# First-batch gates in a recurrence, MLP and expert kernel: another order of units, squares on VectorE, output stores on ScalarE

**Profiler page.** The page is one execution under the profiler, slowest core; times in us unless marked ns, Lnnn a source line. Parts: engine busy times, 40 slices in busy tenths (PEclk is TensorE's granted clock), DMA queues, the critical chain, the costliest instruction groups (busy, mean ns, idle before and its releaser), DMA issues.

```text
span 785.6 us, 13414 instructions
## 1 busy us (share of the span) xinstructions
PE 669.7 (85%) x5376; PEld 525.4 (67%) x5376; DVE 564.3 (72%) x1118; ACT 411.5 (52%) x746; POOL 0.2 (0%) x4
## 2 busy tenths in 40 slices
PE   0026636898999889999999899999999999999998
PEld 0025525776876668876876678876976888778765
DVE  4999894899998447799998368799997365441431
ACT  7503055743677664543777663534777325334564
POOL 0000000000000000000000000000000000000000
PEclk9999667999999999999999999999999999999999
DMA  8384544610019634410029733500057350000001
GB/s 322 125 235 123 122 119 85 221 41 0 1 53 230 183 101 103 162 40 1 1 81 216 191 109 73 201 0 2 1 139 187 102 122 2 1 0 1 2 22 41
DMA packets 95838, 73.87 MB, mean 94 GB/s; under 512 B 10912, under 2 KB 87968, under 8 KB 95136
## 3 DMA queue, kind: packets, MB, share of 16 engines
q1 hardware_dynamic: 95776, 73.01, 33.5%
HBM read 49.34 MB, written 23.65 MB: 93 GB/s over the span
## 4 chain that ended last, share of the span: by engine, by line
PE 49%; DVE 30%; DMA 10%; ACT 4%; SPq 3%; issue 3%; DVEq 0%; ACTq 0%
PE wide L1344 5%; PE wide L1448 5%; PE wide L1419 5%; DVE cv L1061 5%; PE wide L1467 4%; DMA heads_dram<-araw 4%; PE wide L1409 4%; DVE m L890 3%; PE bank L1518 3%; PE wide L1356 3%; PE wide L1502 3%; DVE m L889 2%; DVE heads L1065 2%; PE bank L1419 2%; PE wide L1446 2%
## 5 line engine op out<-in xcount | busy, mean ns | idle before, releaser
L1409 PE MATMUL wide<-x_hi_lo,win_hi 128*128 128x384 f32 x384 | 109.3, 354 | 1.9 <-DVE x_hi_lo L1023 1.9
L1115 DVE TENSOR_REDUCE nmax<-wide 128x1 f32<-128x768 f32 (+2 forms) x96 | 55.3, 618 | 51.2 <-PE wide L1476 50.8
L1419 PE MATMUL wide<-heads,wout 128*128 128x384 f32 x256 | 88.4, 488 | 3.7 <-DVE heads L1065 3.7
L1344 PE MATMUL wide<-heads 96*128 96x128 f32 x384 | 56.1, 307 | 27.2 <-DMA heads<-heads_dram 23.2
L1061 DVE SCALAR_TENSOR_TENSOR cv<-h,wconv,cv 128x768 f32<-128x768 f32 x64 | 64.9, 1014 | 14.9 <-ACT cv L624 13.1
L1409 PEld LDWEIGHTS wide<-x_hi_lo,win_hi 128*128 128x128 f32 x384 | 69.9, 188 | 6.5 <-issue 3.9
L619 ACT ACTIVATE h<-wide 128x384 f32<-128x384 f32 x64 | 31.2, 493 | 80.9 <-PE wide L1409 68.7
L1344 PEld LDWEIGHTS wide<-heads 96*128 96x128 f32 x384 | 51.8, 216 | 32.2 <-DMA heads<-heads_dram 24.1
L1419 PEld LDWEIGHTS wide<-heads,wout 128*128 128x128 f32 x256 | 47.6, 189 | 33.4 <-DVE heads L1065 7.4
L1467 PE MATMUL wide<-attn 64*128 64x512 f32 (+3 forms) x256 | 65.0, 482 | 2.3 <-ACT attn L654 2.3
L1331 PE MATMUL wide<-ident,heads 96*128 96x96 f32 x160 | 19.8, 276 | 54.5 <-DMA heads<-heads_dram 54.5
(11 more groups left out here) (149 smaller groups left out, 1356.3 us busy)
## 6 DMA issues: line engine op xcount, KB each, us to landing
heads<-heads_dram SPq DMA_DIRECT2D x96, 192.0 KB, 4.2
araw<-a_in SPq DMA_DIRECT2D x12, 768.0 KB, 6.5
araw<-qk_in SPq DMA_DIRECT2D x12, 768.0 KB, 6.0
heads_dram<-m SPq DMA_DIRECT2D x24, 384.0 KB, 3.4
heads_dram<-araw SPq DMA_DIRECT2D x24, 384.0 KB, 4.6
v<-v_in SPq DMA_DIRECT2D x4, 1536.0 KB, 8.0
out_dram<-h SPq DMA_DIRECT2D x24, 192.0 KB, 3.4
wout<-w_out_t SPq DMA_DIRECT2D x1, 1536.0 KB, 12.3
```

The source lines that it names most:

```text
L1115: dve.tensor_reduce(nmax[:, t, side:side + 1], slot_scores(t, side), AXX, ALU.max, negate=True).then_inc(s_nm, 1)
L1344: last = MM(low[2 + quad][:, hh * P:(hh + 1) * P], k_of(c, hd), q_of(c, hd), start=True, stop=True)
L1409: last = MM(low[u % 2][:, 0:NT], w[:, k, mt * P:(mt + 1) * P], xs[:, k, n * NT:(n + 1) * NT], start=(k == 0 and part == 0), stop=(k == KT ...
L1419: last = MM(mlp_bank[u][:, 0:NT], wout[:, mt, k * P:(k + 1) * P], hgate(mt)[:, n * NT:(n + 1) * NT], start=(mt == 0), stop=(mt == MT - 1))
```

**Starting point.**

| what | value |
|---|---|
| time, median of 3 runs | 793.66 us (788.25 to 794.44) |
| the profiled execution's own time | 787.33 us |
| its span in the profile | 785.6 us |
| TensorE busy (PE) | 669.7 us, 85% |
| VectorE busy (DVE) | 564.3 us, 72% |
| ScalarE busy (ACT) | 411.5 us, 52% |
| chain that ended last, by engine | PE 49%, DVE 30%, DMA 10%, ACT 4%, SyncE's queue 3% |
| first 144 us: PE / DVE / ACT busy | 53.13 / 113.07 / 61.36 us |

**Computes.**

```python
mag = np.sqrt(a_re * a_re + a_im * a_im)
scale = np.minimum(mag, 0.999) / (mag + 1e-06)
a_re_n, a_im_n = (a_re * scale, a_im * scale)
for t in range(S):
    new_re = ar * S_re - ai * S_im          # ar, ai: gates of token t
    new_im = ar * S_im + ai * S_re
    S_re, S_im = (new_re + kv, new_im)      # kv: outer product of k and v
    y[:, :, t] = np.einsum('bhd,bhde->bhe', q[:, :, t], S_re)
...
h = np.maximum(x @ w_in, 0.0)               # then conv over tokens, sigmoid gate, @ w_out
...
out += mask[..., None] * w[:, :, kk:kk + 1] * ye   # ye: causal attention of one expert
```

**Modification.** Batch 0 is put in another order. The squares of units 1 and 2 move from ScalarE to VectorE (`first_sumsq`); the gates of all three units are normalised among the steps of unit 0; the ten steps of units 1 and 2 run as one pass over both; the decay is made in two calls, of one and of four chunks, instead of three. The transfers of batch 0 are put in an order to match. In all batches the output is stored from ScalarE's queue instead of SyncE's, one side at a time, the first tile of the MLP waits for those stores themselves, and some squares, sums and square roots for the gates of the batch after next are placed later. Cut to its core (counts of semaphores left out):

```diff
@@ sync: the transfers of batch 0, and the output stores taken out
-            def store_out(b, pair):
-                for side in range(2):
-                    sp.wait_ge(s_fe[side], PAIRS * b + pair + 2)
-                for side in (1, 0):
...
-            load_a(0, 0)
+            for u in range(UNITS):
+                load_a(0, u)
...
-            for u in range(1, UNITS):
-                load_a(0, u)
...
             load_qk(0, 1)
+            load_qk(0, 2)
+            move_decay(0, 0, 0, 1)
             store_unit(0, 0)
             load_heads(0, 0)
             load_heads(0, 1)
             load_a(1, 0)
-            move_decay(0, 0, 0, 1)
-            load_qk(0, 2)
             store_unit(0, 1)
             load_heads(0, 2)
-            move_decay(0, 1, 1, 3)
+            move_decay(0, 2, 1, NC - 1)
+            load_a(1, 1)
 
             def main(b):
                 more = b + 1 < B
+                if b == 0:
+                    store_unit(0, 2)
                 load_heads(b, 3)
+                load_heads(b, 4)
                 if b == 0:
-                    load_a(1, 1)
-                    move_decay(0, 2, 3, 5)
-                    store_unit(0, 2)
                     load_a(1, 2)
-                load_heads(b, 4)
                 load_heads(b, 5)
...
-                store_out(b, 0)
...
-                store_out(b, 1)
-                store_out(b, 2)
-                for r in range(2):
-                    sp.wait_ge(s_out[r], 16 * NC // 2 * (b + 1))
-                sp.sem_inc(s_ff, 1)
@@ scalar
             def relu(b, mt):
-                if mt == 1:
-                    act.wait_ge(s_ff, b + 1)
+                if mt == 1 and b:
+                    for side in range(2):
+                        act.wait_ge(s_out[side], 16 * PAIRS * b)
...
+            def store_out(b, pair, side):
+                i = query_tile(pair * E, side)
+                act.wait_ge(s_fe[side], PAIRS * b + pair + 2)
+                act.dma_start(out[bass.ds(b, 1), i * P:(i + 1) * P, :].rearrange("b p n -> (b p) n"),
+                              fin[:, side, :]).then_inc(s_out[side], 16)
...
                     if c + 1 < GAINS:
                         copy_k(b, c + 1)
+                    if b and c == 0:
+                        for side in range(2):
+                            store_out(b - 1, PAIRS - 1, side)
...
-                    if b == 0 and c == 1:
+                    if b == c == 0:
+                        w_squares(0, 1)
                         w_squares(0, 2)
+                        w_ln(0, 1)
+                        w_guess(0, 1)
                         w_ln(0, 2)
                         w_guess(0, 2)
...
+                    if t > E and t % E > 1:
+                        store_out(b, t // E - 1, t % E - 2)
...
-                    if b + 2 < B and t in (6, 9):
+                    if b + 2 < B and t in (7, 10):
                         squares(b + 2, t // 3 - 2)
...
-                if b + 2 < B:
-                    for u in range(2):
-                        magnitude(b + 2, u)
                 for side in range(2):
                     copy_o(b, PAIRS - 1, side)
...
                 for side in range(2):
                     copy_out(b, PAIRS - 1, side)
                 if b + 2 < B:
-                    magnitude(b + 2, UNITS - 1)
+                    for u in range(UNITS):
+                        magnitude(b + 2, u)
...
             guess(0, 0)
-            for u in range(1, UNITS):
-                squares(0, u)
+            nc.scalar.preload_act_table_set("sqrt_and_others")
...
             w_guess(0, 0)
-            w_squares(0, 1)
             copy_k(0, 0)
-            w_ln(0, 1)
-            w_guess(0, 1)
@@ vector
+            def first_sumsq(u):
+                dve.wait_ge(s_a[u], 16)
+                for r in range(2):
+                    TT(m[:, r, unit(u)], araw[:, r, unit(u)], araw[:, r, unit(u)], ALU.mult).then_inc(s_sd, 1)
+                dve.wait_ge(s_sd, 2 * u)
+                TT(m[:, 0, unit(u)], m[:, 0, unit(u)], m[:, 1, unit(u)], ALU.add).then_inc(s_x2, 1)
...
-                    if b + 2 < B and t in (9, 10):
-                        gate_sumsq(b + 2, t - 9)
+                    if b + 2 < B and t == 9:
+                        gate_sumsq(b + 2, 0)
...
                 if b + 2 < B:
-                    gate_sumsq(b + 2, UNITS - 1)
+                    for u in range(1, UNITS):
+                        gate_sumsq(b + 2, u)
@@ vector, first_chunks
                 mask(0, 1)
-                decay(0, 1, 1, 3)
-                cum(0, 2, 1, 0, 2)
                 state_step(0, 0)
-                cum(0, 2, 1, 2, 4)
+                w_sumsq(0, 2)
+                inverse(0, 1)
+                scale_qk(0, 1)
                 state_sum(0, 1)
-                cum(0, 2, 1, 4, 6)
-                mask(0, 2)
-                cum(0, 2, 1, 6, 8)
-                state_step(0, 1)
-                cum(0, 2, 1, 8, HEAD)
-                state_sum(0, 2)
-                cum(0, 2, 1, HEAD, HEAD + 1)
+                qk_products(0, 1, 1)
+                qk_products(0, 1, 0)
+                decay(0, 2, 1, NC - 1)
                 x_low(0, 0)
-                w_sumsq(0, 2)
-                decay(0, 2, 3, 5)
                 inverse(0, 2)
                 scale_qk(0, 2)
                 qk_products(0, 2, 1)
                 qk_products(0, 2, 0)
+                mask(0, 2)
+                state_step(0, 1)
+                state_sum(0, 2)
@@ vector, before the first batch
             gate_sumsq(0, 0)
+            for u in range(1, UNITS):
+                first_sumsq(u)
             norm(0, 0)
             write_w(0, 0)
-            gate_sumsq(0, 1)
-            gate_sumsq(0, 2)
-            cum(0, 0, 1, 0, HEAD + 1)
+            cum(0, 0, 1, 0, 3)
             norm(0, 1)
+            write_w(0, 1)
+            cum(0, 0, 1, 3, 5)
+            norm(0, 2)
+            write_w(0, 2)
+            cum(0, 0, 1, 5, HEAD + 1)
+            decay(0, 0, 0, 1)
+            cum(0, 1, 2, 0, 1)
             w_sumsq(0, 0)
-            write_w(0, 1)
+            cum(0, 1, 2, 1, 3)
             inverse(0, 0)
             scale_qk(0, 0)
             qk_products(0, 0, 1)
             qk_products(0, 0, 0)
-            cum(0, 1, 1, 0, HEAD + 1)
-            decay(0, 0, 0, 1)
+            cum(0, 1, 2, 3, HEAD)
             mask(0, 0)
-            norm(0, 2)
+            cum(0, 1, 2, HEAD, HEAD + 1)
+            state_sum(0, 0)
+            cum(0, 1, 2, HEAD + 1, HEAD + 2)
             w_sumsq(0, 1)
-            write_w(0, 2)
-            state_sum(0, 0)
-            inverse(0, 1)
-            scale_qk(0, 1)
-            qk_products(0, 1, 1)
-            qk_products(0, 1, 0)
```

More of the change, by code:

```diff
@@ L248, in program @@
         s_sq = sem("gate_squares")
+        s_sd = sem("first_gate_squares")
         s_x2 = sem("gate_sumsq")
@@ L311, in program @@
         s_out = [sem("out_long_stored"), sem("out_short_stored")]
-        s_ff = sem("out_buffers_free")
         planes = W[:].rearrange("p (r n i g) -> p r n i g", r=2, n=RUNS, g=GROUP)
@@ L356, in cum_count @@
             if b:
-                calls = (b - 1) * (HEAD * HEAD_OPS + UNITS * FILL_OPS) + UNITS * (HEAD * HEAD_OPS + FILL_OPS)
+                calls = b * (HEAD * HEAD_OPS + UNITS * FILL_OPS) + HEAD * HEAD_OPS
             return calls + min(k, HEAD) * HEAD_OPS + max(k - HEAD, 0) * FILL_OPS
@@ L363, in cum_done, with squares_of @@
             if b == 0:
-                return cum_count(0, u, 1, HEAD + 1)
+                return cum_count(0, 1, UNITS - 1, HEAD + u) if u else cum_count(0, 0, 1, HEAD + 1)
             return cum_count(b, 0, UNITS, HEAD + 1 + u)
         def decays(b, u):
-            return b + UNITS if b else u + 1
+            return b + 2 if b else 1 + (u > 0)
+        def squares_of(b, u):
+            return UNITS * b + u + 1 - (UNITS - 1 if b else 0)
         def cum_slices(k):
@@ L470, in load_heads @@
                                      qk_dram[x, part, c].rearrange("(h d) t -> d h t", d=D)).then_inc(s_hd[c % SLOTS_A], 16)
-            def store_out(b, pair):
-                for side in range(2):
-                    sp.wait_ge(s_fe[side], PAIRS * b + pair + 2)
-                for side in (1, 0):
-                    i = query_tile(pair * E, side)
-                    sp.dma_start(out[bass.ds(b, 1), i * P:(i + 1) * P, :].rearrange("b p n -> (b p) n"),
-                                 fin[:, side, :]).then_inc(s_out[side], 16)
-            sp.sem_inc(s_ff, 1)
-            load_a(0, 0)
+            for u in range(UNITS):
+                load_a(0, u)
             for i, (dst, k) in enumerate(((ident, P), (cmask, P), (tie, E * E), (mask_parts, 4 * P))):
@@ L833, in _ @@
             w_guess(0, 0)
-            w_squares(0, 1)
             copy_k(0, 0)
-            w_ln(0, 1)
-            w_guess(0, 1)
             for b in range(B):
                 main(b)
+            for side in range(2):
```

(11 more changed lines are left out.)

**Outcome.** The kernel now needs 1.6% more time.

The changed kernel takes 801.40 us (median of 4 runs, 800.20 to 805.13) where the kernel before, on the same chips, takes 790.95. The ratio is 1.016, with a 95% interval of 1.0111 to 1.0209: 1.6% slower, 10.5 us by the two medians. The profiled execution has a span of 800.7 us, against 785.6 before.

What follows compares the result with a forecast made beforehand. VectorE was taken to carry the first batch, TensorE to be nearly full from the MLP on (358.40 of 368 us). With 2 to 3 us left of the first batch's 9 and some 4 at boundaries, it forecast 787 us, between 777 and 799.

Steps and rivals of the forecast that it cites:

- joining the steps of units 1 and 2: First batch, VectorE: ten steps run as one pass, 40 operations fewer, saving about 6 us.
- unit 2 leaves VectorE some 9 us earlier: First batch: unit 2 leaves VectorE some 9 us earlier than 109.74, the work put behind it included.
- four squares on VectorE: First batch: added squares and waits, about 0.96 us each, fill time spent waiting for ScalarE; cost perhaps 1 us.
- unit 1 leaves near 91 us: First batch: unit 1 leaves near 91 instead of 72.85, so chunks 2 and 3 stand between unit 2's products and the MLP.
- 2 to 3 us of the 9: Ahead of the first MLP: gain left after late chunks 2 and 3 and ScalarE's work on batch 1's gates.
- the output stores on ScalarE's queue and the later square roots: Batch boundaries: stores no longer behind next batch's transfers, square roots no longer ahead of last copies; some 4 us won.
- The 9.6 us of idle time: Batch boundaries: TensorE's idle time there, within which the some 4 us were to be won.
- The way to the slower side: First batch: four late chunks, loads and ScalarE's gate work in series; MLP at 152, not 144; 802 us; slower 0.17.

**Why the prediction was wrong.**

It forecast 787 us, a little faster; 801.4 was measured, outside its range. The main cause: the new order of transfers in batch 0. SyncE issues in order and waits in order, and the change put a load of batch 1's gates and the store of unit 2, besides a trip of the decay through DRAM as before, ahead of the load of chunk 3, whose data lay ready. It was issued at 105.78 us instead of right behind chunk 2's, at 94.73 (92.87 + 1.86). With that load alone put back behind chunk 2's the changed kernel took 786.27 us, 0.9969 of the time before (0.9931 to 1.0008), where the change as made is at 1.016.

Point by point:

- **That joining the steps of units 1 and 2 saves about 6 us, and that unit 2 leaves VectorE some 9 us earlier: right, and a little low.** One operation over two units took 0.56 us against 0.35 for one, so each of 40 operations saved about 0.14 us. Unit 2 left at 97.5 instead of 109.7, 12.2 us earlier. The savings and costs that were given a figure add up to 6.4 us only; the rest of the 9 was work moved behind unit 2, without a figure.
- **That four squares on VectorE cost perhaps 1 us: right, a little high.** Unit 0's normalisation began at 13.49 us instead of 13.13.
- **That unit 1 leaves near 91 us, and chunks 2 and 3 then stand on the path: right** (88.45).
- **That 2 to 3 us of the 9 are left when those chunks are counted: this is the step that failed.** No sum stood behind the 2 to 3 us, and the order of the queue was put at nothing, although the diff showed the lines changing places. Ahead of the MLP 10.2 us were lost, not 2 to 3 won. TensorE stood 7.22 us for chunk 3's load; and since chunk 2's outputs then came after the time in which ScalarE's work on batch 1's gates had been hidden, that work held up the keys of chunk 4, another 7.34 us of idle. The two are one fault: with the load moved alone, the second idle time vanished too and the MLP began at 138.84 us, 2.5 us earlier than before the change. That this is the gain that the prediction left is in part luck: in that run unit 2 left VectorE 11.4 us earlier, not 9, and 8.9 of these were lost on the way, not 6 to 7. With the load left late and chunk 4's keys copied ahead of the gates' logarithms, 5.3 us came back ahead of the MLP, and the kernel took 793.61 us, 1.0070 of the time before.
- **That the output stores on ScalarE's queue and the later square roots win some 4 us over the boundaries: won where it was forecast, and lost again behind it.** With that part alone, and the first batch as before, the kernel took 787.40 us, 0.9976 of the time before (0.9930 to 1.0023). Before, ScalarE stood 3.96 us for an output store that had been issued behind loads of the next batch; this wait is gone, and TensorE reached the next batch's first scores 4.5 us sooner after the last expert scores (8.8 us instead of 13.3). Then it stood 6.20 us instead of 2.32 for the mask of chunk 0, behind a sum on VectorE that waited for a load of gates two batches ahead. That load stands at the end of a chain of transfers which the change did not shorten: it was issued at 275.34 us instead of 275.21. When the sum was moved out of that place the kernel took 782.45 us, 0.9905 (0.9876 to 0.9934). The 9.6 us of idle time that were quoted as the limit are those of a stretch that begins at 372 us; the first boundary, from 259.75 to 318.96, lies ahead of it. What the stores and the square roots win apart was not run.
- The Trainium skill's page "DMA: Bandwidth & Descriptors", in "Issuing engines are not separate DMA queues", says that starting transfers from several engines saves only the time of issuing them. The trace differs in one place: an issue on ScalarE's queue took 0.34 us, and the wait that went away with the move was 3.96 us. Over the whole kernel 0.9976 shows no gain.
- **The way to the slower side** was named in one sentence: late chunks, their loads and ScalarE's gate work one after the other, the MLP at 152 us instead of 144, and 802 us. That is what happened (153.79 and 801.4), though the sentence did not name the queue that brought it about. The chance of 0.17 for slower was too small, because the order of the queue, which decides between the two cases, was in the diff and was not walked through.

What stays open: 1.24 us more in the first MLP at a lower clock, and 1.60 and 2.55 us more at two boundaries. The longer first MLP shows up again with chunk 4's keys copied early (63.03 us) and not in the other runs; why the clock fell there was not isolated. The two longer boundaries are the wait for the mask once more: in the changed kernel it was 7.30 and 5.39 us, with the first batch as before 6.20 and 3.74. At the first of them the load of gates was issued 16.7 us after the last expert scores instead of 15.7. Why it was later is not shown; in the runs with the first batch as before, the load moved or the copy moved, the boundaries lie within 0.7 us of those before the change.

**What to carry to other kernels.**

When a change moves transfers on a queue that one engine issues in order, write the queue down with the time at which each entry's wait ends: an entry that waits holds up all behind it, however ready they are. A producer that finishes 12 us sooner is worth nothing if another's output, ready earlier still, is queued behind it. And work that costs nothing because it lies in a wait has to be found again in the new order: when the wait moves, the work may land on the path.

**What the runs showed of the hardware.**

- Issuing a transfer is not always cheap. Behind a load of 768 KB and two stores of 384 KB that SyncE had started within the 2 us before, two more stores of 384 KB took 4.33 us to issue, while the two just before them took 1.19; the time is on the queue, and the next load was issued right behind it, at 105.78. Why it took so long is not shown.
- An earlier arrival can cost clock. The 16 score matmuls of a chunk took 1.95 us where TensorE had not stood for the mask, and 3.75 after 6.20 us of idle; from 283.2 to 291.8 us of that kernel the granted clock was 0.67, as a mean of its two levels (1.2 and 2.4 GHz), and then 1.00. The kernel before stood 2.32 us in the same place and had 0.78 over 7.6 us. So part of what was won ahead of the wait was paid behind it, in a slower clock.

The Trainium skill's page "TensorE: Matmul & The Clock Gate", under "What's actually happening", says that the throttled clock is the default and that activity releases it; these rows agree.
